# Two seams of a three-stage kernel: where waits, weight splits, an iota, a root and extra matmuls stand

### What is the reference?

```python
attn_out = _attn_ref(**attn_kwargs)          # batch 4, 8 heads, 768 steps, head size 48
B, H, S, D = attn_out.shape
x = attn_out.transpose(0, 2, 1, 3).reshape(B * S, H * D)      # 3072 x 384
x = _moe_ref(x=x, **moe_kwargs)              # 8 experts, 384 -> 1024 -> 384
return _moe2_ref(x=x, **moe2_kwargs)

# attention, for each step t
y[:, :, t] = einsum('bhd,bhde->bhe', rt, state + einsum('bhd,bhe->bhde', u * kt, vt))
state = wt[:, :, :, None] * state + einsum('bhd,bhe->bhde', kt, vt)

# _moe_ref: cosine logits pick one expert for each token
logits = normalised(x) @ normalised(expert_emb).T / tau
expert_idx = np.argmax(logits, axis=1)
for e in range(E):
    h = np.maximum(x[mask] @ w1[e], 0.0)
    out[mask] = gate_w[mask, None] * (h @ w2[e])

# _moe2_ref: logits = x @ w_gate, and the output has a second gate
eom = 1.0 / (1.0 + np.exp(-(x @ w_output_gate)))
out[mask] = gate_w[mask, None] * eom[mask, e, None] * (h @ w2[e])
```

### What was edited?

SyncE waits for two landed tiles of the first expert stage before it loads the raw weights of expert 1. ScalarE copies the first tile's transposed rows ahead of its wait for the padding stores, in both stages. TensorE runs 14 (stage 1) or 22 (stage 2) matmuls of the identity ahead of the first tile's transposes, in stage 1 behind a wait for the table. The iota of the token numbers stands before the wait for the slots. A root of a value already at hand, whose result is the same, is computed once more ahead of the last unit's row copy. ScalarE's six splits of expert 0 come two units earlier; VectorE's piece 0 is split in the last unit, and pieces 1 and 2 right behind it instead of behind the last slots.

```diff
--- before.py
+++ after.py
@@ -351,6 +351,7 @@
 
 
             pads(0)
+            sp.wait_ge(moes[0]["x_in"], 32)
             for k in range(RAWS, 2 * E * RAWS):
                 if k == (E + 2) * RAWS:
                     pads(1)
@@ -402,10 +403,12 @@
                                      pattern=[[0, H // 2], [1, C]], channel_multiplier=-1).then_inc(a_masked, 1)
 
             def tokens(n, c, q):
-                gp.wait_ge(rts[0]["slots"], n + 1)
+                if n >= NCHUNK:
+                    gp.wait_ge(rts[0]["slots"], n + 1)
                 gp.wait_ge(row_copied, min(B * n + B, UNITS))
                 gp.iota(rows[:, q, :, TOK], [[S, B]], base=c * C, channel_multiplier=1, allow_small_or_imprecise_dtypes=True).then_inc(toks, 1)
                 gp.wait_ge(toks, n + 1)
+                gp.wait_ge(rts[0]["slots"], n + 1)
 
             def scatter(q, blocks):
                 part(gp)
@@ -577,8 +580,8 @@
                     roots(c - 1, c - 1)
                 if c > 0 and b == 2:
                     exps1(c - 1)
-                if u >= UNITS - RAWS:
-                    split_hi(0, 0, u - UNITS + RAWS)
+                if UNITS - RAWS - 2 <= u < UNITS - 2:
+                    split_hi(0, 0, u - UNITS + RAWS + 2)
 
             def first(u, b):
                 check(0, 0)
@@ -595,6 +598,7 @@
             each_unit(act, 1, first, step)
 
             LC = NCHUNK - 1
+            act.activation(en[:, 1:2], en[:, 0:1], ACT.Sqrt).then_inc(e_root, 1)
             copy_row(UNITS - 1, LC, B - 1)
             act.wait_ge(sq_done, UNITS)
             roots(LC, LC)
@@ -671,8 +675,8 @@
                 act.sem_inc(mo["ext"], 1)
                 act.wait_ge(tabs[m], 1)
                 last = act.value_load(tab[0:1, m, TAB_LAST:TAB_LAST + 1], min_val=E - 1, max_val=TILES - 2)
+                copy_xt(0)
                 act.wait_ge(pads_done[m], 16 * E - 16)
-                copy_xt(0)
                 load_rows(1)
                 for n in range(2):
                     relu(0, n)
@@ -781,6 +785,8 @@
                     if c > 0 and b == 2:
                         norms1(c - 1, c - 1)
                         choose1(c - 1)
+                    if u == UNITS - 1:
+                        split_lo(0, 0, 0)
                     if c > 0 and b == 3:
                         place1(c - 1, c - 1, (c - 1) % 2)
 
@@ -909,7 +915,8 @@
             each_unit(v, 2, first, step)
 
 
-            split_lo(0, 0, 0)
+            for q in (1, 2):
+                split_lo(0, 0, q)
             LC = NCHUNK - 1
             v.wait_ge(sq_done, UNITS)
             link(v.reduce_sum(flagp[:, 0:1], wbad[:, :], AXX))
@@ -924,8 +931,6 @@
             v.wait_ge(fl_ready, 1)
             bad = v.value_load(flag[0:1, 0:1], min_val=0, max_val=1)
             place1(LC, LC, LC % 2)
-            for q in (1, 2):
-                split_lo(0, 0, q)
             counts1(link)
             tables(0, link)
             with v.If(bad > 0):
@@ -1254,6 +1259,11 @@
             with pe.Else():
                 pe.nop()
 
+            def keep_busy(n):
+
+                for _ in range(n):
+                    pe.matmul(bank[2][:, 0:P], ident[:, :], ident[:, :], start=True, stop=True, skip_group_check=True)
+
             r2 = rts[1]
             ohr, acc = oha[:, 0, :], oha[:, 1, :]
 
@@ -1340,6 +1350,9 @@
                     last.then_inc(mo["mm2"], 1)
 
                 pe.sem_inc(mo["mm2"], 2)
+                if m == 0:
+                    pe.wait_ge(tabs[0], 1)
+                keep_busy((14, 22)[m])
                 transpose_x(0)
                 for n in range(2):
                     first_product(0, n, 0, E * RAWS * m)
```

### Where does the old version spend its time?

The page is one execution under the profiler, slowest core; times in us unless marked ns, Lnnn a source line. Parts: engine busy times, 40 slices in busy tenths (PEclk is TensorE's granted clock), DMA queues, the critical chain, the costliest instruction groups (busy, mean ns, idle before and its releaser), DMA issues.

```text
span 811.9 us, 21320 instructions
## 1 busy us (share of the span) xinstructions
PE 727.1 (90%) x5494; PEld 638.3 (79%) x5495; DVE 503.7 (62%) x1363; ACT 390.8 (48%) x760; POOL 160.3 (20%) x202
## 2 busy tenths in 40 slices
PE   2898898980899999999999998499999999999994
PEld 2687687760688988888888887379999999999993
DVE  8899899986466674746675675544635444436621
ACT  4565777781355463535464464144534444425521
POOL 5354565553000000000000000001000000010000
PEclk9999999996799999999999999689999999999998
DMA  5655588635543351423352433233505152416110
GB/s 130 148 148 151 156 251 238 176 99 188 185 157 116 117 175 37 135 91 109 117 173 91 141 116 117 91 101 132 202 29 194 49 182 78 157 39 194 39 33 26
DMA packets 50267, 103.73 MB, mean 128 GB/s; under 512 B 7921, under 2 KB 29904, under 8 KB 50224
## 3 DMA queue, kind: packets, MB, share of 16 engines
q1 hardware_dynamic: 29536, 67.18, 26.9%
q10 hardware_dynamic: 15568, 21.76, 9.8%
q0 software_dynamic: 5120, 14.26, 4.8%
HBM read 85.73 MB, written 19.01 MB: 129 GB/s over the span
## 4 chain that ended last, share of the span: by engine, by line
PE 69%; DVE 8%; issue 8%; ACT 5%; DMA 4%; ACTq 2%; SPq 2%; POOL 1%; DVEq 0%; POOLq 0%
PE bank L1303 18%; PE bank L1329 17%; PE bank L1337 10%; PE bank L1308 9%; PE bank L1318 5%; DMA rk<-rk_in 3%; PE bank L1270 2%; PE bank L1292 2%; ACT wall L559 2%; DVE SF L765 2%; DVE Q L756 2%; PE bank L1124 1%; ACTq L246 1%; PE bank L1263 1%; POOL rkp L393 1%
## 5 line engine op out<-in xcount | busy, mean ns | idle before, releaser
L1303 PE MATMUL bank<-wall,xT_hi 128*128 (+1 forms) x660 | 180.1, 409 | 3.3 <-ACT xT_hi L651 3.3
L1329 PE MATMUL bank<-wall,hT_hi 128*128 x880 | 167.2, 341 | 0.8 <-ACT hT_hi L660 0.5
L1329 PEld LDWEIGHTS bank<-wall,hT_hi 128*128 128x128 f32 x880 | 154.6, 189 | 8.1 <-issue 5.5
L869 DVE TENSOR_TENSOR wall<-raw,wall 128x1024 f32 (+1 forms) x96 | 112.0, 1221 | 61.9 <-ACT wall L559 58.6
L1303 PEld LDWEIGHTS bank<-wall,xT_hi 128*128 128x128 f32 x660 | 119.7, 192 | 24.0 <-issue 4.0
L655 ACT ACTIVATE hs<-bank 128x512 f32<-128x512 f32 x110 | 65.1, 592 | 110.6 <-PE bank L1308 103.5
L559 ACT ACTIVATE wall<-raw 128x1024 f32 (+1 forms) x96 | 95.1, 1050 | 42.0 <-issue 42.0
L1308 PE MATMUL bank<-wall,xT_lo 128*128 (+1 forms) x330 | 94.5, 394 | 0.0
L660 ACT ACTIVATE hT_hi<-bank 128x512 fp32r<-128x512 f32 x110 | 59.8, 596 | 68.6 <-PE bank L1318 68.6
L1337 PE MATMUL bank<-wall,hT_lo 128*128 x440 | 91.0, 348 | 0.0
L1030 DVE TENSOR_TENSOR xT_lo<-bank,xT_hi 128x384 fp32r<-128x384 f32 x57 | 31.8, 558 | 87.9 <-ACT xT_hi L651 87.9
(11 more groups left out here) (194 smaller groups left out, 953.7 us busy)
## 6 DMA issues: line engine op xcount, KB each, us to landing
raw<-wall_in SPq DMA_DIRECT2D x96, 512.0 KB, 3.8
xin<-sorted ACTq DMA_DIRECT2D x59, 194.0 KB
rk<-rk_in SPq DMA_DIRECT2D x46, 192.0 KB
v_in<-v_src ACTq DMA_DIRECT2D x24, 192.0 KB
vT<-vT_in ACTq DMA_DIRECT2D x48, 96.0 KB
wb<-w_in SPq DMA_DIRECT2D x46, 96.0 KB
sorted<-padrow SPq DMA_DIRECT2D x16, 194.0 KB, 2.1
sorted<-yrow,slot POOLq DMA_INDIRECT x28, 2.6
```

The lines of the kernel that those rows point to most:

```text
L869: v.tensor_tensor(w_lo[:, slot, cols], raw[:, q], w_hi[:, slot, cols].bitcast(F32), ALU.subtract).then_inc(w_split, 1)
L1303: pe.matmul(bank[n][:, :], xT_hi[:, k, :], w[:, bass.ds(slot, 1), cols].rearrange("p o n -> p (o n)"), start=(k == 0 and w is w_hi), stop= ...
L1329: pe.matmul(bank[2][:, 0:DM], hT_hi[:, j, :], w[:, bass.ds(slot, 1), W2 + j * DM:W2 + (j + 1) * DM].rearrange("p o n -> p (o n)"), start=( ...
```

### How long did it take before?

| | |
|---|---|
| median of 3 runs | 810.31 us (810.2 to 811.85) |
| the profiled execution | 813.64 us, span 811.9 us |
| PE, TensorE matmul | busy 727.1 us (90%) |
| DVE, VectorE | busy 503.7 us (62%) |
| ACT, ScalarE | busy 390.8 us (48%) |
| POOL, GpSimd | busy 160.3 us (20%) |
| chain of work that ended last | PE 69%; DVE 8%; issue 8%; ACT 5%; DMA 4% |
| granted TensorE clock, mean | 0.964 |

### Faster or slower?

New time over old: 0.9907, so faster.

| | before | after |
|---|---|---|
| median | 811.12 us (808.57 to 812.04, 9 runs) | 802.91 us (799.63 to 808.36, 9 runs) |
| ratio | | 0.9907 (95% interval 0.9878 to 0.9936) |
| profiled span | 811.9 us | 804.1 us |
| PE busy | 727.1 us (90%) | 734.2 us (91%) |
| DVE, ACT, POOL busy | 503.7, 390.8, 160.3 us | 503.9, 390.5, 161.2 us |

The forecast was 802.3 us. The slices of the page of after show where the clock now stays up: one slice in the first seam instead of two, and a dent at the second that is nearly gone.

A forecast was written before the change was run, and what follows sets the result against it. Behind each seam TensorE was taken to work nearly without a gap, elsewhere VectorE to bound the attention; savings of 4.5 us (first seam) and 3.5 us (second) gave 810.3 - 8.0 = 802.3 us, range 799.0 to 806.0.

The forecast's parts named there:

- 4.5 and 3.5: Forecast savings in us at the first and the second seam, together 8.0 us.
- The weights' wait saves 2.4 us: First seam: holding the raw weight loads back shortens the first tile's load from 4.85 us, saving 2.4 us.
- The late weights cost 0.8 us: First seam: expert 1's weights start near 207 instead of 199.26, so ScalarE's first split may wait 0.8 us.
- Root, splits and token numbers save 0.6 us: Ahead of the first tile's load: early root counted at 0.4 us after the splits' cost, early token numbers at 0.2 us.
- two splits ahead of the norms: First seam: two splits of 1.22 us before VectorE's norms cut the early root's 1.28 us to 0.4 us.
- The extra matmuls save 3.9 us: Both seams: a raised clock speeds transposes and first products, counted at 2.3 us in the first, 1.6 us in the second.
- The early copy saves 1.9 us: Second seam: copying the transposed tile before the wait for the pads, which lasted until 528.70, saves 1.9 us.

### Why was the prediction right, and where its terms were not?

The prediction said 802.3 us and the time was 802.91 us, 0.93% less than before (0.64 to 1.22%). The direction, the place and the total were right; the split into terms was not. In the traces the two seams together are 7.0 us shorter, 5.5 us in the first and 1.5 us in the second, where I had put 4.5 and 3.5.

**Main cause.** The first seam is 5.5 us shorter, from 41.3 to 35.8 us between the last attention output and the second half of tile 1's first product, from where the loop runs evenly. There the first two tiles' loads no longer run beside six 512 KB weight loads (4.9 and 4.6 us before, 3.1 and 2.4 us after), and VectorE's table is ready 2.2 us sooner behind the last slots (5.9 us instead of 8.1). Both are needed: the weights' wait alone, on the kernel before, shortens the seams by 2.5 us (timed 2.3 us); all else without it, by nothing in the traced execution and by 3.2 us in the timed ones.

- *The weights' wait saves 2.4 us.* Right for the wait alone (2.5 us), too small in company: taking it out of the kernel after lengthened the seams by 7.7 us in the trace (6.2 us of it in the first) and the time by 4.4 us. I took the tile's load with the weights at its length before, 4.85 us. With the rest in place the weights start 0.71 us ahead of it instead of 0.25 us, the load takes 7.1 us, and TensorE's clock falls in the wait.
- *The late weights cost 0.8 us.* They cost nothing: from the loop's first transposes to the second half of tile 1's first product it is 7.68 us before and after, and ScalarE's first three splits there take 2.96 us in both, 3.6 us behind the loop's start in both.
- *Root, splits and token numbers save 0.6 us.* This step failed most. The prediction had put 0.6 us on the early root, the moved weight splits and the early token numbers together. Putting all of them back cost 3.3 us in the seams (timed 2.8 us). Up to the slots they save 1.1 us, not 0.6; my claim that two splits ahead of the norms would eat most of the root was wrong, since moving them back behind the slots brought these no earlier. What I left out of the sum is that the splits had stood in front of the table: it is ready 5.9 us behind the slots instead of 8.1, and the extra matmuls, VectorE's last splits and the second tile's load all follow it. With the two splits alone put back, the seams are 2.1 us longer.
- *The extra matmuls save 3.9 us.* The clock rose as forecast (first six products 1.63 us instead of 2.90), but taking the matmuls out lengthens the seams by only 2.2 us, and alone on the kernel before they made it 0.27% slower (0.07 to 0.46%). What failed is that a microsecond taken off the first products was counted as a microsecond off the end. In the second seam the loop cannot start until the second tile has landed and TensorE's sequencer has read its table values, some 5 us after that load's issue; the loop began 19.7 us behind the start of the seam with the products at the high clock and 20.0 us behind it with them at the low one. What the matmuls do save lies mostly in the first seam (1.4 us) and behind the loop's entry in the second (0.6 us).
- *The early copy saves 1.9 us.* It saves 1.6 us in the second seam. The wait for the pads that it removes was shorter (1.25 us where it was put back). With the wait put back the first six products took 2.90 us again instead of 1.62, which can be the rest; the tile's load had landed later there too, so this is not shown alone.

That the sum came out right is partly luck: the terms that I made too large (matmuls, by 1.7 us) and those too small (table and splits, by 2.7 us) offset each other, and the wait's gain in company was missed too. Taken out one at a time, the four parts cost 7.7, 3.3, 2.2 and 2.0 us, 15.2 us for a gain of 7.0. Such costs do not add up.

Three things stay open. Why the traced execution without the weights' wait lost all of the first seam's gain and the timed ones only part is not settled; 1.5 us of its loss was a low clock in the second seam, where nothing had been edited. Each kernel has one trace, and since the clock alone moved the second seam by 1.5 us there, the size of what the extra matmuls and the early copy are worth in that seam (0.8 and 1.6 us) is uncertain. And 1.0 us of the 7.8 us between the two profiled spans lies ahead of the first seam; that stretch varies from 174.9 to 180.4 us over the traces without following the edits, so it is not credited to the change.

### What carries over to other kernels?

Before pricing a quicker producer at a seam, find what each of its consumers waits for last: here the second tile's load and a few register reads behind it, and they turned saved matmul time into idle time, which in some runs was followed by a low clock. Hold bulk prefetches until the small loads that start a stage have landed, if the stage does not need the bulk for a while. Change a seam as a whole and judge it as a whole: an edit that loses alone (the extra matmuls, +0.27%) can gain in company, and one edit's worth read off the old trace holds only as long as the order of the others stands.

### What did the runs show of the hardware?

- A tile's load of 194 KB took 2.4 to 3.3 us from issue to use beside padding stores or alone (where TensorE stood waiting for it), 4.9 us when six loads of 512 KB had begun to be issued 0.25 us ahead of it, 5.0 us with them 0.44 us ahead and 7.1 us with them 0.71 us ahead.
- Reading one value of a table into TensorE's registers right ahead of a loop showed as 0.64 us of idle time once the read could not hide behind queued matmuls (gap 1.88 us with it there, 1.24 us without).
- In the second seam, behind the 22 extra matmuls, the first six products took 1.62 us where TensorE had stood 1.48 us ahead of the tile's transposes (kernel after), 2.45 us where it had stood 2.39 us there, and 2.90 us where it stood 2.31 us ahead of the transposes and 1.88 us more behind them.
- ScalarE's table load ahead of the root took 1.28 us before and after, and the root followed at once (in before a load at 182.85 and the root at 184.15, with ScalarE's work ahead of the load ended at 182.83). The Trainium skill gives about 1.28 us for the load and a further drain in "ScalarE: Activation LUTs" (What ACT_TABLE_LOAD costs); the first figure agrees, and the rows show no drain on either side of it: in after ScalarE's work ends at 179.70, the load runs from 179.72 and the root starts at 181.01.
- Behind a gap of 1.9 us ahead of the second loop, TensorE's granted clock stayed at 1.00 in four kernels (the third group of six products took 1.64 us) and fell to 0.50 in a fifth (2.51 us), the one that left out the weights' wait in the first seam. Why is open.
- A scatter in the second seam took 2.7 to 3.0 us to the copy that waits for it in the three kernels without the extra matmuls and 3.8 to 4.9 us in those with them, even where the matmuls were only in the first seam. Its cause is open.
